# Reading four heads' states on quarters of the array, one chunk at a time, and awaiting each form by itself

### What does this kernel compute?

```python
# q, k, v: (2, 8, 768, 64)
gamma = 1 - 2 ** (-5 - arange(8))               # one decay per head
for t in range(768):
    state = gamma * state + outer(k[t], v[t])   # (2, 8, 64, 64)
    y[t] = q[t] @ state / 8
x = y as (1536, 512)
h = x @ w_in;   g = max(h, 0) + log1p(exp(-abs(h)));  x = g @ w_out    # w_in 512x2048, w_out 2048x512
h = x @ w_in2;  out = (h * clip(h + 3, 0, 6) / 6) @ w_out2
```

### Which lines change?

The heads are placed anew: head `c // 2 * 4 + row * 2 + c % 2` is at row half `row` and column c, so that two neighbouring heads of the input lie in different columns. q and k are loaded in four transfers for each chunk (64 partitions each, runs of 128 elements where there were 512). The state has 64 columns for each head and no zeros. `read_state` issues eight matmuls of 64 x 64, in the four quarters of the array, where four of 128 x 128 were; y takes half of each of two banks. In chunks 0 to 4 the scores of the next chunk are no longer made ahead (but for chunk 1's), and two weight loads stand later in the order. While chunks 5 to 11 run, the hidden units share bank 5. In the first Strassen round each product waits for its own factors instead of all.

```diff
+def head(row, c):
+    return c // 2 * 4 + row * 2 + c % 2
...
-            state = [sb(f"state{i}", [P, PAIRS, 2, D], at=att) for i in range(2)]
+            state = [sb(f"state{i}", [P, PAIRS, D], at=att) for i in range(2)]
...
+        def hidden_of(layer, f):
+            return hidden[0 if layer == 0 and 2 <= f < 2 + CHUNKS - EARLY else f % 2]
+
         def scores(g):
-            banks = ((0, 1), (5, 6))[g % 2] if g < EARLY else (4, 7)
+            banks = ((2, 5) if g == 1 else (0, 1)) if g < EARLY else (4, 7)
...
+        def y_halves(g):
+            banks = slice(3, 5) if g < EARLY and g % 2 == 0 else slice(6, 8)
+            return psum[:, banks, 0:PAIRS // 2 * C]
+
         def y(g):
-            return psum[:, (3, 4, 7)[g % 3] if g < EARLY else 7, :]
+            return y_halves(g).rearrange("p r (b i) -> p b r i", b=PAIRS // 2)
...
-                for n in range(2):
-                    cols = slice(n * HW, (n + 1) * HW)
-                    sp.dma_start(source(g)[0][:, cols], qk_in[g // NC, g % NC, :, cols]).then_inc(landed(g, n)[0], 16)
+                to = source(g)[0][:, :].rearrange("p (m e i) -> p m e i", e=2, i=C)
+                qk = qk_in[g // NC, g % NC, :, :].rearrange("p (m e i) -> p m e i", e=2, i=C)
+                for row in range(2):
+                    for half in range(2):
+                        sp.dma_start(to[row * D:(row + 1) * D, :, half, :], qk[half * D:(half + 1) * D, :, row, :]
+                                     ).then_inc(landed(g, 0)[0], 16)
...
-            load_plain(0, 0)
             load_qk(3)
             load_kv(3)
-            load_plain(0, 1)
+            load_plain(0, 0)
             load_qk(4)
             load_kv(4)
+            load_plain(0, 1)
             load_qk(5)
...
-                for i, (raw, hi_count) in enumerate(((a11, 1), (a12, 1), (a22, 2), (s1, 3), (s2, 3), (s3, 3), (s4, 3))):
+                for i, (raw, hi_count) in enumerate(((a11, 1), (a12, 1), (s2, 3), (s3, 3), (a22, 2), (s1, 3), (s4, 3))):
                     pool.wait_ge(form_w_hi_ready, 3 * n + hi_count)
-                    hi, lo = form_slot(p, i, i + 1)
-                    last = pool.tensor_tensor(lo, raw, hi, ALU.subtract)
-                last.then_inc(form_w_ready, 1)
+                    hi, lo = form_slot(p, FORM_OF[i], FORM_OF[i] + 1)
+                    pool.tensor_tensor(lo, raw, hi, ALU.subtract).then_inc(form_w_ready, 1)
...
             def renew_state(g):
-                for half in range(2):
-                    rows = slice(half * D, (half + 1) * D)
-                    if g % NC:
-                        last = dve.tensor_tensor(new[rows, :, half, :], upd[rows, :, :], old[rows, :, half, :],
-                                                 ALU.add)
-                    else:
-                        last = dve.tensor_copy(new[rows, :, half, :], upd[rows, :, :])
-                last.then_inc(state_ready, 1)
+                    dve.tensor_tensor(new, upd, aged[:, :, :], ALU.add).then_inc(state_ready, 1)
+                else:
+                    dve.tensor_copy(new, upd).then_inc(state_ready, 1)
...
             mask_scores(0)
+            mask_scores(1)
             for g in range(EARLY):
-                if g + 1 < EARLY:
-                    mask_scores(g + 1)
+                if g > 1:
+                    mask_scores(g)
+                if g:
+                    rest_of_x(g - 1)
                 renew_state(g)
                 if g >= FIRST - 1:
                     split_lo(0, g - (FIRST - 1))
-                if g < FIRST:
-                    rest_of_x(g)
...
             def score(g):
-                if g >= 2:
-                    pe.wait_ge(probs_ready, 2 * (g - 1))
+                if g == 2:
+                    pe.wait_ge(probs_ready, 2)
+                if g > 2:
+                    pe.wait_ge(probs_ready, 2 * g)
...
             def read_state(g):
+                if g == EARLY:
+                    pe.wait_ge(acted, unit(0, 1) + 1)
                 if g % NC:
                     pe.wait_ge(q_dec_ready, states(g))
                     pe.wait_ge(state_ready, states(g))
-                    for a in range(PAIRS):
-                        pe.matmul(y(g)[:, a * C:(a + 1) * C], state[g % 2][:, a, :, :].rearrange("p g d -> p (g d)"),
-                                  q_dec[g % 2][:, a, :], start=(a == 0), stop=False, skip_group_check=True)
+                    for b in range(PAIRS // 2):
+                        for half in range(2):
+                            for row in range(2):
+                                rows = slice(row * D, (row + 1) * D)
+                                c = 2 * b + half
+                                pe.matmul(y_halves(g)[half * D:(half + 1) * D, row, b * C:(b + 1) * C],
+                                          state[g % 2][rows, c, :], q_dec[g % 2][rows, c, :],
+                                          start=(b == 0), stop=False, skip_group_check=True)
...
             def to_hidden(layer, f):
                 pe.wait_ge(w_ready, plain_split(layer, f))
-                if f >= 2:
+                if layer == 0 and 2 < f < 2 + CHUNKS - EARLY:
+                    pe.wait_ge(acted, unit(layer, f - 1) + 1)
+                elif layer == 0 and f == 2 + CHUNKS - EARLY:
+                    pe.wait_ge(x_hi_ready, CHUNKS)
+                    pe.wait_ge(t_ready, FIRST)
+                elif f >= 2:
                     pe.wait_ge(acted, unit(layer, f - 2) + 1)
...
             def to_product(layer, p, i):
-                if p == 0 and i == 0:
-                    pe.wait_ge(form_x_ready, (layer + 1) * PRODUCTS)
-                if i == 0:
-                    pe.wait_ge(form_w_ready, layer * ROUNDS + p + 1)
+                if p == 0:
+                    pe.wait_ge(form_x_ready, layer * PRODUCTS + i + 1)
+                    pe.wait_ge(form_w_ready, products(layer, p, i + 1))
+                elif i == 0:
+                    pe.wait_ge(form_w_ready, products(layer, p, PRODUCTS))
...
             score(0)
             score(1)
             keep_busy(FILL[0])
             read_out(0)
             renew(0)
             keep_busy(FILL[1])
-            for g in range(1, FIRST):
-                score(g + 1)
+            for g in range(1, EARLY):
+                if g > 1:
+                    score(g)
                 read_state(g)
                 renew(g)
                 read_out(g)
-            read_state(FIRST)
-            renew(FIRST)
-            read_out(FIRST)
```

More of the change, by code:

```diff
@@ L78, in decay_tables @@
     lag = n[None, :] - n[:, None]
+    heads = np.array([[head(row, c) for c in range(PAIRS)] for row in range(2)])
     mask = np.where(lag >= 0, gamma[:, None, None] ** np.maximum(lag, 0), 0.0) * scale
-    by_row = gamma.reshape(PAIRS, 2).repeat(D, axis=1).T
+    by_row = gamma[heads].repeat(D, axis=0)
     table = np.zeros((P, T_WIDTH), np.float64)
-    table[:, T_MASK:T_KDEC] = mask.reshape(PAIRS, 2, C, C).transpose(2, 1, 0, 3).reshape(P, H * C)
+    table[:, T_MASK:T_KDEC] = mask[heads.reshape(H)].transpose(1, 0, 2).reshape(P, H * C)
     table[:, T_QDEC:T_MASK] = (by_row[:, :, None] ** (n + 1) * scale).reshape(P, PAIRS * C)
@@ L196, in retention_ffn_kernel @@
         q_decay_landed = sem("q_decay_landed")
-        lead_landed = [[sem(f"{x}_lead_landed{i}") for x in ("q", "k", "kv")] for i in range(FIRST)]
-        ring_landed = [[sem(f"{x}_landed{i}") for x in ("q", "k", "kv")] for i in range(2)]
+        lead_landed = [[sem(f"{x}_lead_landed{i}") for x in ("qk", "kv")] for i in range(FIRST)]
+        ring_landed = [[sem(f"{x}_landed{i}") for x in ("qk", "kv")] for i in range(2)]
         w_landed = [sem(f"w_landed{i}") for i in range(2)]
@@ L251, in landed @@
         def landed(g, n):
-            return (lead_landed[g][n], 16) if g < FIRST else (ring_landed[g % 2][n], 16 * ((g - FIRST) // 2 + 1))
+            count = (64, 16)[n]
+            return (lead_landed[g][n], count) if g < FIRST else (ring_landed[g % 2][n], count * ((g - FIRST) // 2 + 1))
         def plain_job(layer, f):
@@ L339, in load_form @@
                 if p:
-                    sp.wait_ge(form_w_ready, layer * ROUNDS + p)
+                    sp.wait_ge(form_w_ready, products(layer, p, 0))
                 else:
@@ L351, in load_out @@
                 elif p == 0:
-                    sp.wait_ge(form_w_ready, (layer + 1) * ROUNDS)
+                    sp.wait_ge(form_w_ready, products(layer + 1, 0, 0))
                 elif p == 1:
@@ L412, in decay_k @@
                 if g % NC < NC - 1:
-                    pool.wait_ge(*landed(g, 2))
+                    pool.wait_ge(*landed(g, 1))
                     pool.tensor_tensor(k_dec[g % 2][:, :, :], k_rows(g), k_decay.to_broadcast([P, H, D]),
@@ L428, in combine_w @@
                 if n:
-                    pool.wait_ge(form_w_ready, n)
+                    pool.wait_ge(form_w_ready, products(layer, p, 0))
                 pool.tensor_tensor(s1, a21, a22, ALU.add).then_inc(sums_ready, 1)
```

(104 more changed lines are left out.)

11 lines of the change are left out of this document (5 added, 6 removed).

### What did one profiled run look like?

How to read it: one execution, slowest core, us unless ns; L and a number is a source line. 1 busy time by engine, 2 the same in 40 slices (tenths; PEclk the granted TensorE clock), 3 DMA queues, 4 the chain that set the end, 5 groups by cost and what they waited for, 6 DMA issues and landing times.

```text
span 560.0 us, 7697 instructions
## 1 busy us (share of the span) xinstructions
PE 550.9 (98%) x2864; PEld 455.1 (81%) x2864; DVE 403.0 (72%) x615; ACT 268.7 (48%) x435; POOL 186.7 (33%) x208
## 2 busy tenths in 40 slices
PE   7999999999999999999999999999999999999997
PEld 6887888887888888888888888887888888888886
DVE  3776575879787777878667476878788888877653
ACT  1263334676777777767212523444544344434211
POOL 3723420007676555520000000007677776610000
PEclk9999999999999999999999999999999999999999
DMA  8665442231212222221333323232224222221522
GB/s 315 249 210 205 165 157 76 75 113 50 86 55 77 75 76 75 77 76 39 112 107 119 114 75 114 75 114 63 88 71 128 65 76 75 76 75 42 184 76 75
DMA packets 24901, 58.44 MB, mean 104 GB/s; under 512 B 2080, under 2 KB 2080, under 8 KB 24864
## 3 DMA queue, kind: packets, MB, share of 16 engines
q1 hardware_dynamic: 24864, 57.95, 31.0%
HBM read 54.79 MB, written 3.15 MB: 103 GB/s over the span
## 4 chain that ended last, share of the span: by engine, by line
PE 93%; DMA 2%; DVE 2%; SPq 1%; ACT 0%; issue 0%; DVEq 0%
PE psum L892 30%; PE psum L894 29%; PE psum L893 29%; DMA qk<-qk_in 2%; PE psum L843 2%; PE psum L875 1%; PE psum L886 1%; SPq L318 1%; PE psum L862 1%; DVE form_lo L693 1%; SPq L324 0%; DVE g_lo L714 0%; DVE g_lo L718 0%; DVE w_out L619 0%; SPq L327 0%
## 5 line engine op out<-in xcount | busy, mean ns | idle before, releaser
L892 PE MATMUL psum<-g_hi,w_out 128*128 128x512 f32 x384 | 150.2, 391 | 0.0
L894 PE MATMUL psum<-g_hi,w_out 128*128 128x512 f32 x384 | 149.4, 389 | 0.0
L893 PE MATMUL psum<-g_lo,w_out 128*128 128x512 f32 x384 | 149.4, 389 | 0.0
L430 POOL TENSOR_TENSOR sums<-stage 128x256 f32<-128x256 f32 x16 | 15.7, 981 | 239.6 <-DMA stage<-weights_in 239.6
L740 DVE TENSOR_TENSOR sums_h<-psum,sums_h 128x512 f32<-128x512 f32 x96 | 64.5, 686 | 42.9 <-PE psum L894 42.9
L892 PE MATMUL psum<-form_hi,w_in 128*128 128x512 f32 x224 | 87.4, 390 | 1.6 <-DVE form_lo L693 1.6
L893 PE MATMUL psum<-form_lo,w_in 128*128 128x512 f32 x224 | 87.2, 389 | 0.0
L894 PE MATMUL psum<-form_hi,w_in 128*128 128x512 f32 x224 | 87.2, 389 | 0.0
L892 PEld LDWEIGHTS psum<-g_hi,w_out 128*128 128x128 f32 x384 | 72.1, 188 | 15.9 <-issue 1.2
L894 PEld LDWEIGHTS psum<-g_hi,w_out 128*128 128x128 f32 x384 | 72.1, 188 | 15.1
L893 PEld LDWEIGHTS psum<-g_lo,w_out 128*128 128x128 f32 x384 | 72.1, 188 | 14.7
(11 more groups left out here) (94 smaller groups left out, 785.7 us busy)
## 6 DMA issues: line engine op xcount, KB each, us to landing
stage<-weights_in SPq DMA_DIRECT2D x80, 512.0 KB, 3.8
qk<-qk_in SPq DMA_DIRECT2D x16, 256.0 KB, 3.2
kv<-kv_in SPq DMA_DIRECT2D x6, 512.0 KB, 3.5
qk_lead<-qk_in SPq DMA_DIRECT2D x8, 256.0 KB, 6.0
kv_lead<-kv_in SPq DMA_DIRECT2D x4, 512.0 KB, 8.0
out_t<-raw_b SPq DMA_DIRECT2D x8, 256.0 KB, 4.7
out_t<-g_c SPq DMA_DIRECT2D x4, 256.0 KB, 2.1
table<-table_in SPq DMA_DIRECT2D x1, 518.0 KB, 5.1
```

The costliest lines, as they stand in the source:

```text
L430: pool.tensor_tensor(s1, a21, a22, ALU.add).then_inc(sums_ready, 1)
L892: pe.matmul(to, w[0], x[0], start=start, stop=False)
L893: pe.matmul(to, w[0], x[1], start=False, stop=False)
L894: return pe.matmul(to, w[1], x[0], start=False, stop=stop)
```

### How fast was the old version?

| what | value |
|---|---|
| time, median of 3 runs | 562.3 us |
| profiled execution, its own time | 561.73 us |
| its span in the trace | 560.0 us |
| TensorE matmuls busy | 550.9 us (98%), 2864 instructions |
| TensorE weight loads (overlapping) busy | 455.1 us (81%) |
| VectorE busy | 403.0 us (72%) |
| ScalarE busy | 268.7 us (48%) |
| GpSimd busy | 186.7 us (33%) |
| granted TensorE clock, all 40 slices | 9 (90% or more of full speed) |
| DMA in the first two slices of 14 us | 315 and 249 GB/s |
| q and k loads | 24 of 256 KB, two for each chunk |
| a VectorE instruction that finishes one activation (L699) | 0.69 us |

### What did the forecast say?

TensorE was taken to set the end, through when its first weight matmul starts and what leaves its queue afterwards. State reads -1.7, forms -1.6, chunk 5's read +0.5 and start -0.7 summed to -3.5 us: 558.8 us, range 555.6 to 562.6.

### Faster or slower?

New time over old: 1.0079, so slower.

The changed kernel takes 566.2 us (median of four runs, 565.61 to 567.67) where the kernel before takes 562.1 us: a ratio of 1.0079, with a 95% interval of 1.0063 to 1.0095. It is slower by about 4 us; 558.8 us with a range up to 562.6 was forecast. The profiled execution took 565.89 us, its span is 564.1 us (560.0 before).

The account below looks back on a forecast made before the run.

Parts of the forecast that it names:

- the start: Up to the first weight matmul, hanging on chunk 4's q and k landing at 21.25 us: netted at -0.7 us.
- later by about a microsecond in issue: Chunk 4's q and k, going out in four issues of a quarter of the run length: about a microsecond later.
- a weight load moved behind them: One 0.5 MB weight load moves behind chunk 4's q and k in the queue: -1.7 us at 315 GB/s.
- The shorter way from chunk 4's q and k to the first weight matmul: Chunk 3 no longer shares TensorE with chunk 4, so about 3.5 us may follow the landing instead of 6.7.
- The way to slower: Short runs double each chunk's 1.7 us for q and k; start loses 4.4 us, end near 564 us; slower overall: 0.15.
- The read of four states: Layer 0's loop: eight quarter matmuls take 0.61 us instead of 0.89; 0.28 us saved in six chunks, -1.7 us.
- The waits for the forms: Both layers: awaiting each product's own form removes the wait before the first product, -1.6 us.
- One bank for the hidden units: Should cost nothing: VectorE is done with one over a microsecond before the next is written.
- The half microsecond put against the gain for chunk 5's state read: Chunk 5's state read must wait for the second activation, which VectorE finishes after a mask: about +0.5 us.

### Why was the prediction wrong?

**The main cause.** The change loads q and k in transfers that cover 64 of the 128 partitions (of half height, as against full height for 128), and such transfers move about half as much in the same time. With q and k brought in two transfers of all 128 partitions, and all else as changed, the kernel took 556.8 us instead of 566.2; with two transfers of 64 partitions it took 562.2 us. So 5.5 of the 9.4 us hang on the height alone. While half-height transfers run, the rate falls to about 220 GB/s with the DMA engines busy, against about 400 for full height. The time of issuing them does not explain it: with two transfers of 64 partitions chunk 4's q and k were issued by 10.75 us, 1.2 us later than before the change, and TensorE waited for them until 25.43 us, 4.2 us longer than before. The Trainium skill, "SBUF — State Buffer", section "Door 1: the DMA port swizzle", says that partitions 0 to 63 reach only 8 of the 16 ports by which transfers enter, and partitions 64 to 127 only the other 8; the rates in this trace agree with that, though nothing here shows the ports themselves. The other 4 us come on top of half height: runs of 128 elements instead of 512 cost 3 us (563.3 to 566.2), and four transfers with runs of 512 instead of two with runs of 1024 about 1 us (562.2 to 563.3), which is not settled, as the intervals of the two ratios overlap.

**How the slow load reaches the end.** Between the changed kernel and the one with two full-height transfers the spans of the profiled executions differ by 8.4 us (564.1 and 555.7; the medians by 9.4), and three pieces make it up. The first weight matmul starts 4.0 us later (31.77 against 27.75). TensorE then waits 3.0 us for the first activation, since the third weight load lands only at 37.62 us, and ScalarE's fixed order splits it before it makes that activation. That load is late twice over: it waits until 27.79 us for the buffer of the first weight, which landed at 25.27 us, and then queues behind the q, k and v of later chunks. After this stop seven passes (a weight matmul takes three) run slow, 0.38 to 0.76 us each, with a granted clock of 0.66 from 40 to 44 us, that is mostly at the lower level (1.2 GHz). Against 0.50 us for a first pass and 0.23 for the others at the higher level (2.4 GHz) they lose 0.26 + 5 x 0.20 + 0.15 = 1.4 us.

**The step that failed: the start, taken as 0.7 us gained.** The prediction said that chunk 4's q and k would come later by about a microsecond in issue, and more slowly by an amount no row showed, and that a weight load moved behind them and a shorter way from them to the first weight matmul would more than pay for it. The trace shows 3.8 us lost up to that matmul (27.97 to 31.77), and then the 3.0 us wait and the 1.4 us of low clock, of which the prediction had nothing: a mis-sized term and a missed consequence. Both parts of the term were too small. Chunk 4's q and k are issued from 15.40 us on instead of 8.68, not a microsecond later, since sixteen issues for q and k of 0.61 us in the median stand ahead of them where eight of 0.44 us stood, and one weight load fewer; and the slower transfer, which the prediction left without a price, is the main loss. The four short transfers alone, put into the kernel before, moved chunk 4's scores from 21.25 to 30.89 us and the time to 570.4 us.

**The shorter way from chunk 4's q and k to the first weight matmul.** It was put at about 3.5 us instead of 6.7, and it is: 4.0 us after the change, 3.75 us with full-height transfers. But it gains next to nothing, because doing the chunks one at a time costs 3.72 us for each. With full-height transfers chunk 4's q and k were in use by 20.69 us and its scores still began at 24.00 us, so the first weight matmul came only 0.2 us earlier than before (27.75 against 27.97). About a microsecond was lost there to the clock of this execution, 0.59 from 8 to 12 us behind a wait of 1.9 us: with runs of 128 elements at full height, where the clock held at 1.00, chunk 2's scores began at 15.30 instead of 16.56 us and the first weight matmul came at 27.22 us.

**The way to slower was named, with the wrong part of it.** It was that the short runs would double the time of q and k and end the kernel near 564 us. At full height runs of 128 elements cost the kernel nothing that the runs resolve (557.2 against 556.8 us), though they make 34080 packets instead of 24864. They do slow the queue, from 404 to 356 GB/s while it is full (8 to 20 us): chunk 4's q and k land only 0.3 us before its scores, and TensorE waits 0.7 us for the decayed k that is made behind them. A cost of that size is as large as the spread of these runs (0.8 to 0.9 us). The Trainium skill, "DMA: Bandwidth & Descriptors", section "Specifications", has 512 bytes as the least size for full rate. 128 elements are 512 bytes, and this trace does not bear that out: the rate is 12% lower than with runs of 2048 bytes. On top of half height the same short runs cost 3 us (563.3 to 566.2); that they do so because the queue is then the limit is a reading that no run tests by itself.

**What was right.** The read of four states fell from 0.89 to 0.60 us, where 0.28 us was forecast to be saved. From chunk 6's scores to chunk 11's the kernel with full-height transfers takes 44.77 us (42.09 to 86.86) instead of 45.96 (42.65 to 88.61), 1.2 us less for the four reads in between. The waits for the forms, 1.6 us, are gone from TensorE's waits. One bank for the hidden units cost no wait. The half microsecond put against the gain for chunk 5's state read does not appear in TensorE's waits after the change; with the first two weight loads put back at their places in the queue the read did wait, 0.7 us, as forecast.

**What the rest of the change is worth.** Without the half-height transfers it takes 556.8 us against 562.1, 5.3 us less by the medians; the profiled executions differ by 4.3 us (spans 560.0 and 555.7), that of the faster kernel being the slowest of its four, with the stretch of low clock at its start. Of the 4.3 us the six reads make 1.7 and the start 0.2. The forms make about 2.2, more than the 1.6 us of waits: the first matmul on a form starts 3.1 us earlier in the first layer (136.10 against 139.18 us), of which 2.0 us come from the start and the reads, and TensorE's last matmul starts 4.3 us earlier (552.13 against 556.43 us). A stop costs more than the idle time listed for it: matmuls last 0.39 us but start 0.23 us apart, which the last one before a stop does not share, and the first one behind it takes 0.50 us.

### What carries over to other kernels?

Where transfers set the start, keep each of them over all 128 partitions; a new order of heads or rows belongs into the storage in memory, or into the free dimension, rather than into transfers of half the partitions. A gain on the busiest engine is worth only what the start leaves of it: cost a changed load by its shape as well as by its bytes, and follow the transfers queued behind it to the instructions whose fixed order waits for them. Undo the load alone before judging the rest: here the same arithmetic is 0.8% slower or 0.95% faster by how q and k arrive.

### What did the runs show of the hardware that was not expected?

- A transfer of 64 partitions also takes longer to issue: 0.596 us in the median with runs of 512 elements and 0.612 with runs of 128, against 0.436 us for one of 128 partitions. At full height runs of 128 elements take 0.508 us, so the run length matters less to it than the height.
- Two half-height transfers, one for each half of the partitions, one behind the other in the queue, do not make up for each other: the queue moved 299 GB/s from 4 to 24 us, and four of them 303, against 361 at full height.
- The runs of 128 elements at full height take more of the engines' time (32.1% of the span against 29.9%) and move 356 GB/s instead of 404 while the queue is full, and still take no more of the kernel's time that the runs resolve.
- A TensorE stop of 3.0 us cost another 1.4 us after it, in passes of 0.43 us instead of 0.23 (granted clock 0.66 from 40 to 44 us). In the kernel with two transfers of 64 partitions a stop of 2.7 us was followed by a granted clock of 0.57 in the same stretch; in the one with four transfers of 64 partitions and runs of 512 elements, after a stop of 1.9 us, it stayed at 1.00. With two full-height transfers a stop of 1.9 us at 5.8 us was followed by 0.59 from 8 to 12 us.
